# The attention's transposes as sixteen 64x64 products with the identity, in place of four 128x128 transposes

## What was changed

Each 128x128 transpose of the probabilities becomes four products of a 64x64 block with a 64x64 block of the identity, one for each quadrant of the array. The blocks land in PSUM in another order: the bank is that of the queries' half `c`, and within it come the pairs (a, b). The value products read the copied probabilities in that order. The waits, the copy and the number of words are as before.

```diff
                 banks = att_banks[which if k < EARLY else BANKS_LATER]
-                for t in range(KD):
-                    a, b = t // 2, t % 2
-                    last = nc.tensor.transpose(banks[:, a, 256 + b * P:256 + (b + 1) * P],
-                                               sets[which]["probs"][:, a, b * P:(b + 1) * P], ident[:, :])
+
+
+                for a in range(2):
+                    for b in range(2):
+                        at = 256 + (2 * a + b) * CHUNK
+                        for c, j in ((0, 0), (1, 1), (0, 1), (1, 0)):
+                            rows = slice(c * CHUNK, (c + 1) * CHUNK)
+                            cols = slice(j * CHUNK, (j + 1) * CHUNK)
+                            keys = slice(b * P + j * CHUNK, b * P + (j + 1) * CHUNK)
+                            last = nc.tensor.matmul(banks[cols, c, at:at + CHUNK], sets[which]["probs"][rows, a, keys],
+                                                    ident[rows, rows], start=True, stop=True)
                 last.then_inc(transposed, 1)
...
                 v = sets[which]["v"]
-                probs_t = sets[which]["probs"].rearrange("p a (b c n) -> p a b c n", b=2, c=2)
+                probs_t = sets[which]["probs"].rearrange("p c (a b n) -> p c a b n", a=2, b=2)
...
                             last = nc.tensor.matmul(o[cols, b, h, c * CHUNK:(c + 1) * CHUNK],
-                                                    v[rows, a, 2 * b + c, :], probs_t[rows, a, b, c, :],
+                                                    v[rows, a, 2 * b + c, :], probs_t[rows, c, a, b, :],
                                                     start=True, stop=True)
```

## The computation

```python
scores = scale * np.matmul(q_c, k_c.transpose(0, 1, 2, 4, 3))   # blocks of 64
scores = scores - np.max(scores, axis=-1, keepdims=True)
attn = np.exp(scores)
attn = attn / (np.sum(attn, axis=-1, keepdims=True) + 1e-09)
out = np.matmul(attn, v_c)
...
x = np.ascontiguousarray(attn_out.transpose(0, 2, 1, 3)).reshape(B * S, H * D)
# layer 1: h = x @ w_in (512 to 2048); r = max(h, 0); g = s * (r * r) + b; g @ w_out (2048 to 512)
# layer 2: h = x @ w_in; g = h * tanh(softplus(h)); g @ w_out
```

## Baseline

| | |
|---|---|
| time, median of 3 runs | 839.49 us (839.39 to 839.55) |
| the profiled execution | 839.34 us, span 837.5 us |
| granted TensorE clock, mean | 0.999 of full speed |
| TensorE, products | busy 831.4 us, 99% of the span |
| TensorE, weight loads (beside the products) | 701.4 us, 84% |
| VectorE | 541.1 us, 65% |
| ScalarE | 355.1 us, 42% |

### Its profile

One profiled execution on the slowest core, in us unless ns is written; L12 is line 12 of the kernel. 1 busy time (PEld: TensorE's weight loads), 2 busy tenths in 40 slices (PEclk: granted clock), 3 DMA queues, 4 the chain that ended last, 5 costly groups with the idle time before them and its releaser, 6 DMA issues.

```text
span 837.5 us, 12387 instructions
## 1 busy us (share of the span) xinstructions
PE 831.4 (99%) x5097; PEld 701.4 (84%) x5097; DVE 541.1 (65%) x922; ACT 355.1 (42%) x619; POOL 6.2 (1%) x10
## 2 busy tenths in 40 slices
PE   8999999999999999999999999999999999999998
PEld 7788888888998888888888888888888888888897
DVE  6756654335546343345558888877887778777886
ACT  4534342223323222333454545544464446444554
POOL 2000000000000000000000000000000000000000
PEclk9999999999999999999999999999999999999999
DMA  9432211001111100012220000100010001000100
GB/s 340 177 117 87 101 38 38 8 32 38 40 39 38 38 14 1 1 47 86 94 76 1 26 25 1 51 1 0 1 51 0 1 1 39 12 2 1 50 2 27
DMA packets 16985, 36.45 MB, mean 44 GB/s; under 512 B 1696, under 2 KB 7584, under 8 KB 16928
## 3 DMA queue, kind: packets, MB, share of 16 engines
q1 hardware_dynamic: 16928, 35.66, 12.4%
HBM read 30.93 MB, written 4.72 MB: 43 GB/s over the span
## 4 chain that ended last, share of the span: by engine, by line
PE 98%; DVE 1%; ACT 0%; issue 0%; DVEq 0%; ACTq 0%
PE sums L437 16%; PE sums L439 16%; PE sums L438 16%; PE pre L417 16%; PE pre L419 15%; PE pre L418 15%; PE pre L370 1%; PE pre L340 1%; PE pre L352 1%; PE pre L469 1%; DVE acts L724 0%; DVE row_max L721 0%; PE pre L390 0%; PE pre L384 0%; PE pre L385 0%; PE sums L370 0%
## 5 line engine op out<-in xcount | busy, mean ns | idle before, releaser
L437 PE MATMUL sums<-g_hi,down_hi 128*128 128x512 f32 (+1 forms) x636 | 236.1, 371 | 0.7 <-DVE g_lo L788 0.7
L439 PE MATMUL sums<-g_hi,down_lo 128*128 128x512 f32 (+1 forms) x636 | 234.4, 369 | 0.0
L438 PE MATMUL sums<-g_lo,down_hi 128*128 128x512 f32 (+1 forms) x636 | 234.4, 369 | 0.0
L417 PE MATMUL pre<-x_hi,up_hi 128*128 128x512 f32 (+1 forms) x632 | 233.7, 370 | 0.1
L419 PE MATMUL pre<-x_hi,up_lo 128*128 128x512 f32 (+1 forms) x632 | 232.4, 368 | 0.0
L418 PE MATMUL pre<-x_lo,up_hi 128*128 128x512 f32 (+1 forms) x632 | 232.3, 368 | 0.0
L775 DVE SCALAR_TENSOR_TENSOR area<-area,s_col 128x512 f32<-128x512 f32 (+1 forms) x80 | 56.0, 700 | 196.3 <-ACT area L581 196.0
L581 ACT ACTIVATE area<-pre 128x512 f32<-128x512 f32 (+1 forms) x80 | 44.3, 554 | 231.3 <-PE pre L419 229.5
L437 PEld LDWEIGHTS sums<-g_hi,down_hi 128*128 128x128 f32 x636 | 119.9, 188 | 21.4 <-DVE g_lo L788 0.9
L439 PEld LDWEIGHTS sums<-g_hi,down_lo 128*128 128x128 f32 x636 | 119.9, 188 | 20.1
L438 PEld LDWEIGHTS sums<-g_lo,down_hi 128*128 128x128 f32 x636 | 119.9, 189 | 19.5
(11 more groups left out here) (85 smaller groups left out, 560.0 us busy)
## 6 DMA issues: line engine op xcount, KB each, us to landing
area<-qk_dram SPq DMA_DIRECT2D x16, 512.0 KB, 3.8
area<-w_in_dram SPq DMA_DIRECT2D x12, 512.0 KB, 3.5
area<-w_out_dram SPq DMA_DIRECT2D x10, 512.0 KB, 3.4
out_dram<-acts SPq DMA_DIRECT2D x16, 256.0 KB, 2.4
area<-v_dram SPq DMA_DIRECT2D x15, 256.0 KB, 4.0
acts<-w_out_dram SPq DMA_DIRECT2D x6, 512.0 KB, 4.6
acts<-w_in_dram SPq DMA_DIRECT2D x4, 512.0 KB, 5.2
acts<-qk_dram SPq DMA_DIRECT2D x2, 512.0 KB, 5.2
```

What stands on the lines that cost most here:

```text
L417: nc.tensor.matmul(y, w_hi, xh, start=d == 0, stop=False)
L437: nc.tensor.matmul(y, w_hi, gh, start=f == 0, stop=False)
L438: nc.tensor.matmul(y, w_hi, gl, start=False, stop=False)
L439: last = nc.tensor.matmul(y, w_lo, gh, start=False, stop=f == KF - 1)
```

## Forecast, written ahead of the run

The prediction took TensorE as the bound (98% of the chain that ended last is its own work) and summed 839.5 + 5.3 (fourteen later units) + 0.8 (four early units) = 845.6 us, with a range of 843.8 to 847.0.

## On the chip

Change in run time: +1.0%.

The changed kernel takes 847.79 us (median of 5 runs, 846.98 to 849.53), the kernel before on the same chip 839.44 us: 8.35 us slower, a ratio of 1.0100 with a 95% interval of 1.0089 to 1.0111. That lies above the range of 843.8 to 847.0. The profiled execution took 846.98 us, the shortest of the five; its span is 845.2 us, 7.7 us more than before.

What follows compares the result with a forecast made beforehand.

Steps and rivals of the forecast that it cites:

- the fourteen later units: Transpositions between the first layer's products: TensorE pays each longer block in full, 0.38 us times 14, or 5.3 us.
- the price of the new block: Sixteen 64x64 float32 products in a transposition, issued as 32 instructions like the value products: 0.82 us against about 0.44.
- The count of instructions in the rows: In the transposition block, four transposes are four instructions; sixteen 64x64 products stand as 32, two for each product.
- the bound on the four early units: Early transpositions among filler products and waits: 1.5 us added if TensorE pays each, nothing if waits hide them; estimate 0.8.
- The rival named in the prediction: Identity products one instruction each: block 0.41 us against 0.44, total 839.0 us, not slower; chances within 0.2% 0.06, faster 0.02.

## Review

### Why the prediction was right in direction and too low

**The main cause of the 8.35 us, priced rightly: giving up the transposing form in the fourteen later units, 5.2 us.** The prediction took the price of the new block from value products of the same type and tile (0.82 us) and that of the old from the trace (0.44), and reached 5.3 us for the fourteen units that stand between the products of the first layer. With the change in those units alone the kernel took 844.78 us against 839.57, and in the changed kernel's timeline such a block takes 0.83 us. The count of instructions in the rows was the right thing to read: four transposes are four instructions, sixteen float32 products are 32. With four plain 128x128 products in place of the four transposes the kernel took 845.93 us, 6.4 us more than before. So the loss is that of the form and not of the small tiles, which give back a little (a block of 0.83 us instead of 0.90).

The Trainium skill, "TensorE: Matmul & The Clock Gate" (Terms, entry xbus), says that the transposing mode is 4 times faster for float32. Here the two blocks take 0.90 and 0.44 us, a factor of 2: eight loads with products against four, with the starts about 0.11 us apart in both.

Part of the small block's price is its entry and exit. In the changed kernel's timeline a value block and a score block stand side by side:

```profile
47.63 0.39 PE L426 MATMUL pre<-x_hi,up_lo 128*128 128x512 f32 x1
47.95 0.69 PE L377 MATMUL pre<-area 64*64 64x64 f32 x32
48.46 0.65 PE L340 MATMUL pre<-area 64*64 64x64 f32 x32
...
49.38 0.39 PE L445 MATMUL sums<-g_lo,down_hi 128*128 128x512 f32 x1
```

Both together cost 49.38 - 47.63 - 0.46 = 1.29 us (0.46 are two ordinary steps between the layer's products), one alone 0.83; so the second block costs 0.46, and about 0.37 us are paid once per group. The Trainium skill, "TensorEngine Tiling (Array Packing)" (Key Properties), says that changing the tiling mode drains TensorE. The trace agrees as far as this difference goes, and the plain 128x128 block has no such rest: eight starts 0.11 us apart make up its 0.90. No run shows the drain itself.

**The step that failed: the bound on the four early units.** The prediction let them cost between nothing and four times the longer block, 1.5 us, and put 0.8 in the sum. With the change in those four alone the kernel took 842.76 us, 3.2 us more. With the other 5.2 us this gives the whole 8.35. The bound was wrong because it priced only the work of the added instructions, and not the time until they reach the engine. At the start TensorE runs through 64x64 products at 32 pairs (a weight load and a product each) in about 0.5 us, while the data loads keep the DMA engines full, and its next packet of instructions came after it was needed. TensorE stood still twice inside a transposition, at the 223rd pair and behind the 348th: 0.56 and 0.55 us in the changed kernel, 0.65 and 1.65 with the early units alone. In the changed kernel's trace, whose start is 2.3 us longer than before, the two stretches with a stop lose 1.3 us of it.

After the 1.65 us stop the granted clock was 0.50 for some 3.4 us. That happened in the longest of those runs, and 849.53 us, the longest run of the changed kernel, is also its only one with a mean clock as low as 0.998. But such a run is not the change's own: the kernel before had one too, 842.46 us at 0.998, where its other runs beside it took 839.2 to 839.8.

Three runs carry the late instructions. With sixteen unrelated small products added to the kernel before, a stop of 0.30 us appeared ahead of the same 223rd pair, in an untouched transposition. With part of the data loads held back until the first transposition was done, the packet came at 9.96 us instead of 12.24, no stop was left, and the same change in the early units cost 0.84 us (841.21 against 840.37). With the loads held back and the transposes as before it came at 9.76 us instead of 11.64. By that up to 2.4 of the 3.2 us are late instructions with what follows from them. The share is an estimate: the runs of these two kernels lie up to 2.5 us apart, and a later wait for ScalarE, which both have, can hide part of the longer blocks. The start of unit 2's scores, which wait for their load in some traces, also varied, from 7.88 to 9.37 us, and why is open.

The Trainium skill, "Runtime: NRT & Kernel Launch" (Instruction fetch mechanics), says that instructions come in blocks of 256 (16 KiB) over a DMA queue of the engine's own, and that crossing a block is mostly hidden. The trace agrees with the block: 1,008 instructions more are four packets more, of 16,384 bytes, and the stops are 251 loads and products apart. It disagrees on the hiding at the start of this kernel; behind the start no such stop is seen.

**The rival named in the prediction did not come.** Products with the identity going as one instruction each, at half the price, would have ended at 839.0 us. The rows of the changed kernel count 32 instructions for sixteen products.

### What to carry to other kernels

Price a replaced block between the same neighbours, from the start of the product ahead to the second behind, and count its instructions: a float32 transpose is one, a plain float32 product with the identity is two, and the small tiles did not win that back. Where many short instructions are added while data loads fill the DMA engines, look for idle time ended by "issue" inside a block that has no wait, and for the instruction queue's packet shortly before its end, and measure the stop from start to start (0.78 us here, where the profile's idle time says 0.56); a bound from the work alone (here 1.5 us) can be half of what is lost (3.2).

### What the runs showed of the hardware that was not expected

- TensorE went on 1.3 to 1.6 us after the end of the instruction packet that it lacked (five stops in three traces).
- A packet of instructions that moves at 12.0 to 12.3 us in the three traces with such stops moved at 9.96 us once data loads were held back and 62 data packets, 46.8% of the engines' time, stood beside it.
- One stop of 1.65 us was followed by a granted clock of 0.50 for about 3.4 us. Stops of 0.65 us and less were not, and neither was a wait of 2.15 us for a load at 7.2 us in another trace.
- Four plain float32 128x128 products with the identity cost TensorE 0.90 us between the layer's products, the same in the transposing form 0.44, and sixteen 64x64 ones 0.83.
